# Fused attention and two expert layers in fp32: zero-operand matmuls ahead of the first scores, two items in plain fp32, and routing in batches of 8, 4, 4 and 8 tiles

## The chip, the cores and the metric

The kernel runs on one core of a Trainium2 chip. Times are device microseconds of that core for one whole execution. The engines are named as the profile names them: PE is TensorE (PEld its weight loads), DVE is VectorE, ACT is ScalarE, POOL is GpSimd, SP is SyncE, and a name with a q behind it (SPq) is the engine's sequencer as it issues a DMA.

## What is computed

Three stages in a row, all inputs and outputs fp32.

```
attention:  4 batches x 8 heads x 768 tokens, head size 64; each chunk of 32 queries sees 8 memory
            keys and a window of 16 + 32 + 8 keys:   a = softmax(q k^T / 8),  out = a v
experts:    x [3072, 512];  logits = x @ w_gate + modality_bias[modality_id];  e = argmax(logits)
            out[token] = softmax(logits)[e] * (relu(x @ w1[e]) @ w2[e])        8 experts, 512-1024-512
dense:      h = x @ w_in [512, 2048];  g = h if h > 0 else exp(h) - 1;  out = g @ w_out [2048, 512]
```

With these inputs only three experts get tokens: 283, 1284 and 1505, which is 3 + 11 + 12 = 26 items of 128 tokens.

## The kernel before, in words

**Attention.** The loop goes over 24 tiles of 128 tokens. For tile g PE computes the scores of tile g+1 (`score`, L553), turns the probabilities of tile g (L563), turns the output of tile g-1 (`turn_x`, L572), computes the gate logits of tile g-2 (`gate`, L584) and the outputs of tile g (L596). DVE takes the row maximum (L1024), subtracts it (L1028) and divides (L1043); ACT takes the exponential and copies what PE turned. SP loads `qk` (L349) and `v` (L355) of a tile into one of four buffers in `W_plain`. Those buffers hold zeros between the values, which POOL (L410 to L414) and DVE (L992 to L996) write once at the start. PE begins when POOL's constants are there (L543).

**Routing.** `ROUTES` cuts the 24 tiles into four batches. Behind the last tile of a batch, DVE picks the experts (`choose`), PE counts the ranks (`ranks_in`, L605), DVE computes the slots (`place`, L1096), and POOL scatters each tile's rows to the DRAM tensor `xs` with an indirect DMA (L446). `x` has 12 buffers, so the division of tile g waits for the scatter of tile g-12. After the batch `FIRST_ROUTE`, which ends with tile 15, `pick_first` takes the expert with the most tokens so far. SP then loads its `w1` (L361, two pieces of 1 MB), waits until all 16 tiles are scattered, loads the rows of the first two items from `xs` (L366) and then `w2` (L368).

**The seam.** Items are blocks of 128 tokens of one expert. Everywhere but in attention an fp32 product is made of three fp32r matmuls: each operand is split into a high part (ACT rounds it) and a low part (DVE subtracts). Items 0 and 1 follow the attention directly: ACT makes the high weights (`high_w`, L872) and DVE the low ones (`low_w`, L1140) piece by piece, `layer1_first` (L653 to L656) starts on the high ones, and later items use `layer1` (L665 to L667) and `layer2` (L681 to L683). `turn_rows` (L637) and `turn_h` (L674) turn the operands. Behind the last routing batch DVE works out the tables of all items (L1176 on), SP pads the eight regions of `xs` (L384, eight DMAs) and waits for them and for every scatter before it loads the rows of item 2 (L374). Weights of later experts are split by POOL (`split`, L476 and L478) while PE works on the items.

**Dense stage.** The last stage runs from about 470 us on and is not touched.

Each engine runs its own queue in program order; what stands in it is written out by hand and tied together by semaphores.

## Time and profile before

| | us |
|---|---|
| median of 3 runs | 1027.1 |
| lowest and highest | 1021.13 and 1027.73 |
| the profiled execution | 1019.07 |
| its span, first to last instruction | 1017.5 |
| mean granted TensorE clock | 0.991 of full |

All shares, positions and durations below come from the profiled execution; its span leaves out 1.57 us around it. It is shorter than each of the three timed runs, by 8.0 us against their median.

### The profile page before, as it was taken

The page shows a single profiled execution, that of the slowest core. Times are in us where ns is not written, and L with a number is a line of the kernel's source. Part 1 is how long each engine was busy: PE and PEld are TensorE (multiplying, and loading weights), DVE is VectorE, ACT ScalarE, POOL GpSimd, SP SyncE. Part 2 cuts the span into 40 slices and gives each one's busy share as a digit, 9 for nine tenths or more (in the row PEclk, how much of TensorE's full clock was granted, in tenths as well). Part 3 has the DMA queues.
Part 4 walks back from the last instruction along what each step waited for, and adds up shares of the span by engine and source line. Part 5 has one row for each costly group of instructions (what it writes and reads, how often), then busy time and mean ns, then how long its engine had stood idle before and what let it go on. Part 6 is the DMA issues. An engine that isn't in the chain of part 4 may idle for free.

```text
span 1017.5 us, 16466 instructions
## 1 busy us (share of the span) xinstructions
PE 978.1 (96%) x5904; PEld 804.1 (79%) x5905; DVE 401.3 (39%) x698; ACT 325.0 (32%) x554; POOL 176.3 (17%) x124
## 2 busy tenths in 40 slices
PE   5999878999999999999999999999999999999996
PEld 4988756888888888877888888888888888888885
DVE  5667671222222222224443444434343443434332
ACT  2443332222222222232333333333333333333331
POOL 4032329000281910037000100100010000001001
PEclk9999889999999999999999999999999999999999
DMA  7999774311133521203010101100110100001001
GB/s 283 317 324 325 263 228 135 124 41 41 41 124 124 162 85 45 89 25 131 1 42 1 42 1 42 42 1 1 41 41 0 41 9 32 0 0 42 1 1 41
DMA packets 30286, 84.73 MB, mean 83 GB/s; under 512 B 4512, under 2 KB 4512, under 8 KB 30240
## 3 DMA queue, kind: packets, MB, share of 16 engines
q1 hardware_dynamic: 17488, 47.83, 14.3%
q0 software_dynamic: 8192, 29.39, 8.5%
q10 hardware_dynamic: 4560, 6.88, 1.8%
q8 instruction: 31, 0.51, 0.2%
q14 instruction: 15, 0.12, 0.0%
HBM read 62.54 MB, written 21.54 MB: 83 GB/s over the span
## 4 chain that ended last, share of the span: by engine, by line
PE 93%; DVE 2%; ACT 1%; DMA 1%; issue 1%; SPq 0%; POOLq 0%; DVEq 0%; ACTq 0%
PE duo L793 9%; PE duo L794 9%; PE duo L795 9%; PE solo L681 5%; PE solo L683 5%; PE solo L682 5%; PE duo L665 5%; PE duo L667 5%; PE duo L666 5%; PE solo L801 4%; PE solo L803 4%; PE duo L801 4%; PE solo L802 4%; PE duo L803 4%; PE duo L802 4%; PE duo L674 2%
## 5 line engine op out<-in xcount | busy, mean ns | idle before, releaser
L793 PE MATMUL duo<-mem_r,W 128*128 128x512 f32 x384 | 153.5, 400 | 0.1
L794 PE MATMUL duo<-mem_r,W 128*128 128x512 f32 x384 | 151.8, 395 | 0.0
L795 PE MATMUL duo<-mem_r,W 128*128 128x512 f32 x384 | 151.0, 393 | 0.0
L971 ACT ACTIVATE mem<-mem 128x512 f32<-128x512 f32 x96 | 60.7, 632 | 268.1 <-DVE mem L1305 268.1
L1308 DVE SCALAR_TENSOR_TENSOR mem<-duo,mem 128x512 f32<-128x512 f32 x96 | 66.3, 691 | 130.7 <-ACT mem L973 130.7
L525 POOL DMA_INDIRECT out<-staging,mem x24 | 23.2, 966 | 510.6 <-DVE staging L1296 507.3
L1305 DVE TENSOR_SCALAR mem<-duo 128x512 f32<-128x512 f32 x96 | 66.3, 691 | 112.8 <-PE duo L795 112.1
L1310 DVE TENSOR_TENSOR mem_r<-mem,mem_r 128x512 fp32r<-128x512 f32 x96 | 69.5, 724 | 66.9 <-ACT mem_r L975 66.9
L681 PE MATMUL solo<-W,mem_r 128*128 (+1 forms) x208 | 84.9, 408 | 4.9 <-issue 4.9
L665 PE MATMUL duo<-W,mem_r 128*128 (+1 forms) x200 | 81.7, 409 | 6.9 <-DVE mem_r L1146 6.9
L795 PEld LDWEIGHTS duo<-mem_r,W 128*128 128x128 f32 x384 | 72.1, 188 | 17.4
L793 PEld LDWEIGHTS duo<-mem_r,W 128*128 128x128 f32 x384 | 72.4, 189 | 16.9 <-issue 0.7
L794 PEld LDWEIGHTS duo<-mem_r,W 128*128 128x128 f32 x384 | 72.5, 189 | 15.5
L975 ACT ACTIVATE mem_r<-mem 128x512 fp32r<-128x512 f32 x96 | 60.7, 632 | 72.6 <-DVE mem L1308 72.6
L683 PE MATMUL solo<-W,mem_r 128*128 (+1 forms) x208 | 82.8, 398 | 0.0
L682 PE MATMUL solo<-W,mem_r 128*128 (+1 forms) x208 | 82.7, 398 | 0.0
L667 PE MATMUL duo<-W,mem_r 128*128 (+1 forms) x200 | 79.6, 398 | 0.0
L666 PE MATMUL duo<-W,mem_r 128*128 (+1 forms) x200 | 79.6, 398 | 0.0
L801 PE MATMUL solo<-W,mem_r 128*128 128x512 f32 x192 | 76.4, 398 | 0.0
L801 PE MATMUL duo<-W,mem_r 128*128 128x512 f32 x192 | 75.6, 394 | 0.2
L803 PE MATMUL duo<-W,mem_r 128*128 128x512 f32 x192 | 75.7, 394 | 0.0
L803 PE MATMUL solo<-W,mem_r 128*128 128x512 f32 x192 | 75.5, 393 | 0.0
(193 smaller groups left out, 1506.6 us busy)
## 6 DMA issues: line engine op xcount, KB each, us to landing
W_plain<-in_qk SPq DMA_DIRECT2D x48, 312.0 KB, 5.2
W_plain<-in_v SPq DMA_DIRECT2D x48, 260.0 KB, 4.3
staging<-in_moe_w POOLq DMA_DIRECT2D x8, 1024.0 KB, 6.9
mem<-xs SPq DMA_DIRECT2D x27, 257.0 KB, 2.8
ys<-mem ACTq DMA_DIRECT2D x26, 256.5 KB, 3.8
mem<-ys SPq DMA_DIRECT2D x6, 1026.0 KB, 5.3
W_plain<-in_moe_w SPq DMA_DIRECT2D x4, 1024.0 KB, 11.5
staging<-in_moe_w_in POOLq DMA_DIRECT2D x4, 1024.0 KB, 7.2
```

Of the source, the lines that this page charges most:

```text
L665: nc.tensor.matmul(psH[:, n, :], xh[j][:, kk, :], w_high, start=(kk == 0), stop=False)
L666: nc.tensor.matmul(psH[:, n, :], xh[j][:, kk, :], w_low, start=False, stop=False)
L667: done = nc.tensor.matmul(psH[:, n, :], xl[j][:, kk, :], w_high, start=False, stop=(kk == KD - 1))
L681: nc.tensor.matmul(psY[j][:, :], hh[:, kk, :], w_high, start=(kk == 0), stop=False)
L682: nc.tensor.matmul(psY[j][:, :], hh[:, kk, :], w_low, start=False, stop=False)
L683: done = nc.tensor.matmul(psY[j][:, :], hl[:, kk, :], w_high, start=False, stop=(kk == KF - 1))
L793: nc.tensor.matmul(psA[f % 2], w_in_at(0, kk, f), gxh[j][:, kk, :], start=(kk == 0), stop=False)
L794: nc.tensor.matmul(psA[f % 2], w_in_at(0, kk, f), gxl[j][:, kk, :], start=False, stop=False)
L795: done = nc.tensor.matmul(psA[f % 2], w_in_at(1, kk, f), gxh[j][:, kk, :], start=False, stop=(kk == KD - 1))
L801: nc.tensor.matmul(psR[t], gh[f % 4][:, rows_t], w_out_at(0, f), start=(f == 0), stop=False)
L802: nc.tensor.matmul(psR[t], gh[f % 4][:, rows_t], w_out_at(1, f), start=False, stop=False)
L803: return nc.tensor.matmul(psR[t], gl[f % 4][:, rows_t], w_out_at(0, f), start=False, stop=(f == KF2 - 1))
```

## The change

Three things are changed together.

1. PE no longer waits for POOL's constants at its start. It first runs nine matmuls on a zeroed part of `probs[1]` (`keep_warm`), then the scores of tile 0, then eight more of the same. The zeros of buffer 0 are written half by POOL and half by DVE, each with its own semaphores, and come first on DVE. The exponentials of tile 1, which overwrite the zeros, wait for the matmuls.
2. Items 0 and 1 use plain fp32 matmuls on the unsplit weights: `w1` is loaded into the two staging buffers, `w2` into `W_plain` where the attention's buffers were, which makes it wait for the outputs of tile 21. The split weights of this expert are still made, but are needed only from item 2 on, and `high_w` and `low_w` stand later in the queues of ACT and DVE. POOL's use of the staging buffers waits for the plain matmuls and for the splits.
3. The routing batches are 8, 4, 4 and 8 tiles instead of 8, 8, 4 and 4. The first expert is still picked from 16 tiles, one step earlier in DVE's queue; the counting matmul moves into `ranks_in`.

The functions `layer1_first` and `count` are gone. The diff, cut to its core:

```diff
+WARM, WARM_BETWEEN = 9, 8
...
-ROUTES = ((0, 8), (8, 8), (16, 4), (20, 4))
+ROUTES = ((0, 8), (8, 4), (12, 4), (16, 8))
...
-FIRST_ROUTE = 1
+FIRST_ROUTE = 2
...
+        hp = [Area(mem, a.at + F * j, X_AT).take(KF, P) for j in range(2)]
+        xp = [Area(mem, B_AT + KD * P * j, A_AT).take(KD, P) for j in range(2)]
...
-            return raw[n // PIECES][:, at:at + PIECE]
+            return staging[n][:, :] if n < PIECES else W_plain[:, at:at + PIECE]
...
                 for h in range(2):
+                    if g == 0:
+                        sp.wait_ge(side_zero[h], 1)
+                    elif g < NBUF and h == 0:
+                        sp.wait_ge(keys_zero[j], 2)
                     sp.dma_start(qk_in[j][h:P:2, K_COLS * h:K_COLS * h + K_PITCH], qk[g, HD * h:HD * h + HD]).then_inc(qk_loaded[j], 16)
...
+            sp.wait_ge(summed, N_TILES - NBUF + 2)
...
-            for h in range(2):
-                nc.gpsimd.memset(v_win[0][:, h, :], 0.0).then_inc(values_zero[0], 1)
+            nc.gpsimd.memset(probs[1].rearrange("p r k h -> p (r k h)"), 0.0).then_inc(warm_zero, 1)
+            nc.gpsimd.memset(key_sides(0)[1], 0.0).then_inc(side_zero[1], 1)
+            nc.gpsimd.memset(v_win[0][:, 1, :], 0.0).then_inc(value_zero[1], 1)
...
+                    pool.wait_ge(layer2_done, FIRST_ITEMS + 1)
...
+            pool.wait_ge(h_done, 2 * FIRST_ITEMS + 1)
+            pool.wait_ge(split_done, PIECES)
...
-            pe.wait_ge(pool_consts, 4)
+            pe.wait_ge(warm_zero, 1)
+
+            def keep_warm(n):
+
+                for _ in range(n):
+                    done = nc.tensor.matmul(psXT[:, 0:P], probs[1][:, 0, :, :].rearrange("p k h -> p (k h)"),
+                                            probs[1][:, 1, :, :].rearrange("p k h -> p (k h)"), start=True, stop=True)
+                done.then_inc(pe_warm, 1)
...
-                nc.tensor.matmul(rk_ps, ones, earlier[:, :, 0:R_MAX], start=False, stop=True).then_inc(ranked, 1)
-
-            def count(b):
-
-                pe.wait_ge(slots_ready, b + 1)
-                nc.tensor.matmul(n_ps, ones, chosen[:, :, 0], start=True, stop=True).then_inc(counted, 1)
-
+                done = nc.tensor.matmul(rk_ps, ones, earlier[:, :, 0:R_MAX], start=False, stop=True)
+                if b == FIRST_ROUTE or b == N_ROUTES - 1:
+                    done = nc.tensor.matmul(n_ps, ones, earlier[:, :, R_MAX], start=True, stop=True)
+                done.then_inc(ranked, 1)
+
+            keep_warm(WARM)
             score(0)
+            keep_warm(WARM_BETWEEN)
+            pe.wait_ge(pool_consts, 4)
...
-            turn_x(N_TILES - 1)
             gate(N_TILES - 2)
...
+            def layer1_plain(j, n, part):
+
+                pe.wait_ge(first_staged[part], 16)
+                for k in range(KD // PIECES):
+                    kk = KD // PIECES * part + k
+                    done = nc.tensor.matmul(psH[:, n, :], xp[j][:, kk, :], first_raw(part)[:, F * k + BANK * n:F * k + BANK * n + BANK],
+                                            start=(kk == 0), stop=(kk == KD - 1))
+                return done
+
+            def layer2_plain(j, part):
+
+                pe.wait_ge(first_staged[PIECES + part], 16)
+                for k in range(KF // PIECES):
+                    kk = KF // PIECES * part + k
+                    done = nc.tensor.matmul(psY[j][:, :], hp[j][:, kk, :], first_raw(PIECES + part)[:, D * k:D * k + D],
+                                            start=(kk == 0), stop=(kk == KF - 1))
+                return done
...
             turn_rows(0, 0, 0)
+            turn_x(N_TILES - 1)
+            pe.wait_ge(xh_ready, 1)
+            layer1_plain(0, 0, 0)
             gate(N_TILES - 1)
-            pe.wait_ge(xh_ready, 1)
-            pe.wait_ge(xl_ready, 1)
-            pe.wait_ge(split_high, 1)
-            layer1_first(0, 0)
+            layer1_plain(0, 0, 1).then_inc(h_done, 1)
+            turn_rows(1, 1, 0)
+            layer1_plain(0, 1, 0)
             ranks_in(N_ROUTES - 1)
-            pe.wait_ge(split_high, 2)
-            layer1_first(1, 0)
-            pe.wait_ge(split_done, 1)
-            layer1_first(0, 1)
-            count(N_ROUTES - 1)
-            pe.wait_ge(split_done, 2)
-            layer1_first(1, 1, last=True)
-            turn_rows(1, 1, 0)
+            layer1_plain(0, 1, 1).then_inc(h_done, 1)
             pe.wait_ge(xh_ready, 2)
-            pe.wait_ge(xl_ready, 2)
             pe.wait_ge(h_ready, 1)
-            layer1(1, RANK, 0)
+            layer1_plain(1, 0, 0)
+            layer1_plain(1, 0, 1).then_inc(h_done, 1)
             turn_h(0, 0)
-            layer1(1, RANK, 1)
-            layer2(0, 0, 0)
+            layer1_plain(1, 1, 0)
+            layer1_plain(1, 1, 1).then_inc(h_done, 1)
+            pe.wait_ge(hh_ready, 1)
+            layer2_plain(0, 0)
             turn_h(1, 1)
-            layer2(1, 1, 0)
+            layer2_plain(0, 1).then_inc(layer2_done, 1)
+            pe.wait_ge(hh_ready, 2)
+            pe.wait_ge(rows_known, 1)
+            layer2_plain(1, 0)
             turn_rows(2, 0, 1)
+            layer2_plain(1, 1).then_inc(layer2_done, 1)
...
+                if g == 1:
+                    act.wait_ge(pe_warm, 2)
...
+            def plain_x(i):
+                act.wait_ge(rows_turned, i + 1)
+                nc.scalar.activation(xp[i].rearrange("p k s -> p (k s)"), psX0[:, :], ACT.Copy).then_inc(xh_ready, 1)
+                nc.scalar.activation(tags[:, 2 * i:2 * i + 2], rows[i][:, D:ROW], ACT.Copy).then_inc(tags_ready, 1)
+            def plain_h(i):
+                act.wait_ge(h_turned, i + 1)
+                nc.scalar.activation(hp[i].rearrange("p k s -> p (k s)"), psHT[:, :, :].rearrange("p b c -> p (b c)"), ACT.Copy).then_inc(hh_ready, 1)
...
+            plain_x(0)
             copy_xT(N_TILES - 1)
-
-
-            high_x(0, 0)
+            plain_x(1)
+            weigh(N_ROUTES - 1)
+            relu(0, 0, 0)
             high_w(0)
-            weigh(N_ROUTES - 1)
+            relu(0, 0, 1)
             high_w(1)
-            relu(0, 0, 0)
+            relu(1, 1, 0)
+            plain_h(0)
+            relu(1, 1, 1)
             high_w(2)
-            relu(0, 0, 1)
-            high_x(1, 1)
+            plain_h(1)
             high_w(3)
-            relu(1, 1, 0)
-            high_h(0)
-            relu(1, 1, 1)
-            high_h(1)
             high_x(2, 0)
...
+            nc.vector.memset(key_sides(0)[0], 0.0).then_inc(side_zero[0], 1)
+            nc.vector.memset(v_win[0][:, 0, :], 0.0).then_inc(value_zero[0], 1)
...
+                if g_ == FIRST_AT:
+                    pick_first()
                 sums(g_)
...
-            low_w(0)
             take_ranks(N_ROUTES - 1)
             place(N_ROUTES - 1)
-            low_w(1)
...
-            low_w(2)
-            low_w(3)
-            low_h(0)
+            low_w(0)
+            low_w(1)
...
+            low_w(2)
...
             take_y(0, 0)
+            low_w(3)
             low_x(2, 0)
             low_x(3, 1)
             take_y(1, 1)
```

**PE at the start of the program, before, as the queue has it.** Rows are a line, an operation and its operands; a row with x15 stands for 15 more of the kind. `solo1` is where the zero matmuls write, `duo0` holds the scores, `solo0` the turned probabilities, `duo1` the outputs.

```order
L553 MATMUL duo0<-W_plain0 32x128 [waits qk_loaded0,pool_consts]
L553 MATMUL duo0<-W_plain0 32x128 x15
L553 MATMUL duo0<-W_plain0 32x128 [waits qk_loaded1]
L553 MATMUL duo0<-W_plain0 32x128 x15
L563 MATMUL solo0<-mem 128x128 [waits probs_ready]
L563 MATMUL solo0<-mem 128x128 x3
L596 MATMUL duo1<-W_plain0,mem 32x130 [waits probsT_ready,v_loaded0]
L596 MATMUL duo1<-W_plain0,mem 32x130 x15
```

**PE at the same place, changed.**

```order
L564 MATMUL solo1<-mem 128x128 [waits warm_zero]
L564 MATMUL solo1<-mem 128x128 x8
L576 MATMUL duo0<-W_plain0 32x128 [waits qk_loaded0]
L576 MATMUL duo0<-W_plain0 32x128 x15
L564 MATMUL solo1<-mem 128x128 x8
L576 MATMUL duo0<-W_plain0 32x128 [waits qk_loaded1,pool_consts]
L576 MATMUL duo0<-W_plain0 32x128 x15
L586 MATMUL solo0<-mem 128x128 [waits probs_ready]
L586 MATMUL solo0<-mem 128x128 x3
```

Nine zero matmuls stand ahead of the first scores and eight behind them, and the wait for the constants is now at the second scores.

**PE at the seam, before**, from the last turn of the attention to the first matmuls of item 0. `solo1` is the turned `x`, `solo0` the turned rows of item 0, `solo2` the gate logits, `duo0` layer 1.

```order
L572 MATMUL solo1<-mem 128x128 [waits xT_ready,x_ready]
L572 MATMUL solo1<-mem 128x128 x3
L584 MATMUL solo2<-mem 128x8 [waits xT_ready]
L584 MATMUL solo2<-mem 128x8 x3
L637 MATMUL solo0<-mem 128x128 [waits rows_loaded0]
L637 MATMUL solo0<-mem 128x128 x3
L584 MATMUL solo2<-mem 128x8 [waits xT_ready]
L584 MATMUL solo2<-mem 128x8 x3
L655 MATMUL duo0<-W,mem_r 128x512 [waits split_high,xl_ready,xh_ready]
L656 MATMUL duo0<-W,mem_r 128x512
L655 MATMUL duo0<-W,mem_r 128x512
L656 MATMUL duo0<-W,mem_r 128x512
```

**PE at the seam, changed.**

```order
L607 MATMUL solo2<-mem 128x8 [waits xT_ready]
L607 MATMUL solo2<-mem 128x8 x3
L660 MATMUL solo0<-mem 128x128 [waits rows_loaded0]
L660 MATMUL solo0<-mem 128x128 x3
L595 MATMUL solo1<-mem 128x128 [waits xT_ready,x_ready]
L595 MATMUL solo1<-mem 128x128 x3
L674 MATMUL duo0<-staging0,mem 128x512 [waits first_staged0,xh_ready]
L674 MATMUL duo0<-staging0,mem 128x512
L607 MATMUL solo2<-mem 128x8 [waits xT_ready]
L607 MATMUL solo2<-mem 128x8 x3
L674 MATMUL duo0<-staging1,mem 128x512 [waits first_staged1]
L674 MATMUL duo0<-staging1,mem 128x512
```

The rows of item 0 are turned ahead of the last turn of `x`, layer 1 reads `staging` and waits only for the loaded piece and ACT's copy, and the gate of the last tile stands between two of its pieces.

**PE at the end of item 1, changed** (before, item 2's rows are turned behind all of layer 2, and layer 2 waits for split weights). `solo1` takes the rows of item 2.

```order
L683 MATMUL solo0<-W_plain0,mem 128x512 [waits first_staged2,hh_ready]
L683 MATMUL solo0<-W_plain0,mem 128x512 x3
L701 MATMUL duo1<-mem 128x128 [waits h_ready]
L701 MATMUL duo1<-mem 128x128 x7
L683 MATMUL solo0<-W_plain0,mem 128x512 [waits first_staged3]
L683 MATMUL solo0<-W_plain0,mem 128x512 x3
L683 MATMUL solo2<-W_plain0,mem 128x512 [waits first_staged2,rows_known,hh_ready]
L683 MATMUL solo2<-W_plain0,mem 128x512 x3
L660 MATMUL solo1<-mem 128x128 [waits rows_loaded0,xl_ready]
L660 MATMUL solo1<-mem 128x128 x3
L683 MATMUL solo2<-W_plain0,mem 128x512 [waits first_staged3]
L683 MATMUL solo2<-W_plain0,mem 128x512 x3
```

The turn of item 2's rows, which waits for `rows_loaded0`, now stands ahead of the second half of item 1's layer 2, and a wait for the item table (`rows_known`) stands ahead of the first half.

## Rows read from the trace of the kernel before

**Rows 1.** The profile's page: PE's busy time, and the chain that ended last by engine.
```profile
PE 978.1 (96%) x5904; PEld 804.1 (79%) x5905; DVE 401.3 (39%) x698; ACT 325.0 (32%) x554; POOL 176.3 (17%) x124
PE 93%; DVE 2%; ACT 1%; DMA 1%; issue 1%; SPq 0%; POOLq 0%; DVEq 0%; ACTq 0%
```

**Rows 2.** The chain that ended last, first 23 us: start, duration, what.
```profile
6.06 5.38 DMA W_plain<-in_qk
11.48 1.94 PE duo L553 x32
...
15.24 1.96 PE duo L596 x32
...
20.48 1.09 PE duo L596 x32
21.58 0.87 PE duo L553 x32
```

**Rows 3.** The timeline of all engines, first 4 us: start, duration, what, idle before.
```profile
0.97 1.86 POOL L410 MEMSET W_plain<- 128x1040 f32 x2 [0.29 <-POOLq L1370]
...
1.41 1.45 DVE L992 MEMSET W_plain<- 128x736 f32 x2 [0.22 <-DVE mem L990]
...
2.88 1.22 SPq L349 DMA_DIRECT2D W_plain<-in_qk  x2
```

**Rows 4.** The timeline near the end of the attention: first weights, a division.
```profile
97.89 1.02 SPq L361 DMA_DIRECT2D W_plain<-in_moe_w  x2
...
99.83 0.69 DVE L1043 TENSOR_TENSOR mem<-duo,mem 128x512 f32<-128x512 f32 x1 [0.68 <-DMA xs<-mem]
```

**Rows 5.** PE's timeline over the seam, rows with a wait, and the turns.
```profile
113.42 0.66 PE L572 MATMUL solo<-mem 128*128 128x128 f32 x4 [1.32 <-DVE mem L1043]
...
148.60 0.47 PE L681 MATMUL solo<-W,mem_r 128*128 128x512 f32 x1 [2.42 <-issue]
...
158.09 0.50 PE L665 MATMUL duo<-W,mem_r 128*128 x1 [1.68 <-DVE mem_r L1146]
...
166.20 0.50 PE L665 MATMUL duo<-W,mem_r 128*128 x1 [1.81 <-DVE mem_r L1146]
```

**Rows 6.** The chain that ended last: `gate` (L584), `turn_h` twice, an item apart, `turn_rows` (L637).
```profile
110.28 0.79 PE solo L584 x8
...
169.26 0.87 PE duo L674 x8
172.92 0.44 PE solo L637 x4
...
181.82 0.87 PE duo L674 x8
```

**Rows 7.** Windows: busy time and (instructions) of each engine, PEclk, DMA share, GB/s.
```profile
115.00:121.50 6.50, 5.34 (x20) 4.60 (x19) 4.58 (x13) 4.40 (x5) 0.44 (x1) 0.50 1.01 315
...
149.00:153.00 4.00, 4.00 (x12) 3.11 (x11) 3.59 (x9) 0.00 (x0) 2.49 (x2) 0.57 0.80 329
```

**Rows 8.** The timeline: last ranks, last scatter batch, pads, load of item 2's rows.
```profile
121.99 0.39 PE L606 MATMUL solo<-mem 128*128 128x64 f32 x2
...
123.67 2.29 DVE L1140 TENSOR_TENSOR W<-W_plain,W 128x2048 fp32r<-128x2048 f32 x1
...
123.91 2.88 POOL L446 DMA_INDIRECT xs<-mem  x1 [8.47 <-DVE mem L1096]
...
126.95 9.34 SPq L384 DMA_DIRECT2D xs<-mem  x8
127.10 0.96 POOL L446 DMA_INDIRECT xs<-mem  x1 [0.30 <-issue]
```

**Rows 9.** Queries by line, from issue to landing: `xs` loads (L374), scatters (L446).
```profile
L374 SPq DMA_DIRECT2D mem<-xs x4: 338/353/360, 141.5 to 166.1; - x4
...
DMA to landing us min/median/max: 3.0/4.7/7.7
...
DMA to landing us min/median/max: 5.1/8.1/9.7
```

64 lines of the change are left out of this document (24 added, 40 removed).

## The prediction

> **What bounds the kernel now.** I read the page first. PE is busy for 978.1 us of the 1017.5 and makes 93% of the chain that ended last [rows 1], so only two things can move the time: less work on PE, or fewer places in which PE waits or runs at its lower clock. The diff touches the start and the stretch between attention and items, so I read the chain there. At the start the first 32 score instructions on the chain take 1.94 us, and later ones 0.87 us; the outputs take 1.96 and later 1.09 [rows 2]: PE runs at half speed until about 19 us. At the seam PE turns the last `x` at 113.42 and begins layer 1 of item 2 at 158.09 and of item 3 at 166.20 [rows 5]. From 166 us on PE is never short of work: the items follow each other 12.56 us apart [rows 6]. So what is gained by the time layer 1 of item 2 begins is kept to the end, if nothing behind it is late. I take the whole change as the shift of that one start, in the time of the profile of before.
>
> **Part A, the start.** The first `qk` load is issued at 2.88, behind 1.45 us of DVE memsets over both halves [rows 3]. With a half on DVE and a half on POOL it can go at about 1.9, and the load of tile 1 goes some 0.95 us earlier too, since fewer zeros stand ahead of it. That load takes 5.38 us and lands when the second scores start, at 11.48 [rows 2]; now it would land at about 10.5. POOL begins its memsets at 0.97 and does 1040 columns in 0.93 us [rows 3], so the 512 zero columns are there at 1.5, and PE starts then instead of at the first load. Nine matmuls of 128 columns at half clock cost some 0.43 us each (below, a plain matmul of 512 columns is put at 0.87 at full clock; a quarter of that doubled), which is 3.9 us, ending at 5.4. The scores of tile 0 follow at about 6.7, and eight more zero matmuls behind them. If the clock is up by then, these take 1.7 us and are done at 9.3, ahead of the load. If it is not, they take 3.5 us, the scores before them 1.9, and the second scores start at 12.1, or 0.6 later than before, but at full clock.
> From the second scores at 11.48 to the second outputs at 20.48 the chain before takes 9.0 us [rows 2]: two copies of ACT with their handing over, an estimated 1.5, and 7.5 of PE. At full clock PE's part would be half, 3.7 less; I take 3.4, as the clock rises shortly before the end of it. So the late case gains 3.4 - 0.6 = 2.8 us, and the early one 3.4 + 1.0 = 4.4, of which I take back 0.4, as DVE, with the bias work in its queue, then becomes the one that PE waits for. I take the middle, **3.5 us**. The bounds are 4.4 and, should zeros leave the clock where it is, a loss of 0.6.
>
> **Part B, the batches.** Three routing batches still fall inside the loop, so their cost on DVE and PE is paid three times as before, at other tiles. The 0.68 us that DVE waits for a scatter at 99.83 [rows 4] goes, because tile 20 now needs a scatter of the batch that ends with tile 11, long done. Picking the first expert is the same work, moved ahead of one division. Its `w1` is loaded about 2 us earlier than 97.89 [rows 4]; it is hidden either way, since PE wants it after 113. The rows of items 0 and 1 wait for 4 scatters instead of 8, at 1.27 us a piece (0.96 and 0.30 idle, [rows 8]), so they are there 5 us earlier and also hidden. I take **0.7 us**, between 0 and 2.
>
> **Part C, the seam, PE's work.** A product of three fp32r matmuls costs 3 x 0.234 = 0.70 us, from (12.56 - 0.87 - 0.44) / 48 for an item [rows 6]. A plain fp32 matmul of 512 columns isn't in the trace. The nearest is a score matmul, 128 columns wide onto one strip of 32 rows: 16 of them are 32 instructions in the profile and take 0.87 us [rows 2], or 54 ns for an instruction. Four neighbours write four different strips. If all four strips run at once, each strip has 4 matmuls in 0.87 us, so one takes 0.217 us, which scales to 0.87 us for 512 columns. If only two ran at once it would be half, 0.43 us. So the price lies between 0.43 and 0.87. I take 0.87, as the code changes the strip with each matmul and I see nothing that would make one strip wait for another.
> The Trainium skill says in "FP8 and Floating Point Precision", TensorE Precision Notes, that true fp32 makes four passes through the array; four passes of 512 columns at 2.4 GHz would be an estimate of 0.85 us. By that rule the plain form is slower on PE than the three matmuls it replaces, by 0.15 us for each product, and speaks against this part of the change. By the lower bound it would be faster by 0.27.
> Two items have 32 such products, so PE's work grows by 32 x 0.17 = 5.4 us. What goes in exchange are the waits. Between 113.42 and 158.09 lie 44.7 us. The matmuls of two items need 96 x 0.234 = 22.5 of them; turning three sets of rows, two of `h` and the `x` takes 3 x 0.44 + 2 x 0.87 + 0.45 = 3.5; two gates and the ranks 2.2 [rows 6]. So 16.5 us are waits (2.42 and 1.68 among them, [rows 5]) and half clock (0.50 and 0.57 of full in two stretches, [rows 7]).
>
> **Part C, the new schedule.** One gate and the turn of item 0's rows now fit into the 1.32 us for which PE waits ahead of 113.42 [rows 5]. From 113.42, with nothing late: `x` 0.45, 4 products 3.5, gate 0.8, rows 0.45, 4 products with ranks 3.5 + 0.9, and so on: 32 products make 27.8, all turns ahead of item 2 make 0.45 + 2 x 0.44 + 2 x 0.87 = 3.1, gate and ranks 1.7. That is 32.6 us, which ends at 146.0. ACT's copies (0.6 us) and its two copies of `h` (1.03) each have another product beside them, and no split weight is on the way. DVE and ACT still make these, four times 2.3 and 1.9 us, behind the tables; by my count the last is done at about 147, and `xl` of item 2 behind it.
> The new wait is at the turn of item 2's rows, which PE reaches 4 products (3.5 us) before the end, at 142. These rows need all pads and all scatters. Ranks were counted at 121.99 and the first scatter issued at 123.91 [rows 8]; the new order counts them at about 121.3, as the last batch's logits come two products later but nothing else is in the way. The scatters then start at 122.9, and there are 8 instead of 4: the last is issued at 122.9 + 7 x 1.27 = 131.8 and lands 8.1 us later (5.1 to 9.7, [rows 9]), at 140. But a DVE operation of 2.29 us on the weights beside a scatter made it last 2.88 instead of 0.96 [rows 8], and two such operations now stand behind the tables, where scatters still run; 2 x 1.9 puts the landing at 143.8 at the most. The pads, 9.34 us of issues [rows 8], start 3 us earlier than at 126.95 and are out of the way at 139. So the load goes at 140 to 143.8, say 142, and takes 3.0 to 4.7 us [rows 9]. PE has the rows at 146, turns them, and does its last 3.5 us. Layer 1 of item 2 begins at 150, against 158.09: **8.1 us** gained. With all early it is 146.5 (11.6 us gained), with all late 153 (5 us).
> The skill's "GPSIMD Engine Reference", Specifications, says that GpSimd's way into SBUF is shared with VectorE and contended for by operations with two SBUF inputs, as these are. The trace agrees, with its 2.88 us.
> POOL's first split now waits for layer 2 of item 1. Its expert is needed at item 12 at the earliest, so some 100 us cover it. SP's wait for the outputs of tile 21 is over when the rows of item 0 are loaded. ACT's new wait at tile 1 is over before its input comes, or costs what the late case of part A has.
>
> **Sum.** 3.5 + 0.7 + 8.1 = 12.3 us. The profiled execution goes from 1019.1 to 1006.8. It lies 8.0 us below the median of the timed runs, and I expect the shift, not the offset, to change: 1027.1 - 12.3 = **1014.8**.
>
> **The rivals.**
> *Item 2's rows are the bound.* All scatters and pads late, layer 1 of item 2 at 153 or a little later, the gain 5.0 + 4.2 = 9.2: 1017.9. For it speak 16 transfers where there were 12, and two long DVE operations beside them; against it, that half of them had landed before in time.
> *The zeros don't lift the clock, or only late.* Part A gives 0 instead of 3.5: 1018.3. For it: before, PE had worked from 11.48 with short pauses and ran at full clock only at about 19 [rows 2]. Against it: the zero matmuls fill the pauses.
> *A plain matmul costs 0.43.* PE's work falls by 32 x 0.44 = 14 us, but item 2's rows arrive at 146 all the same, and only the 1.8 us behind them shrink: layer 1 of item 2 at about 148, and the time 1013.
> *The half clock comes with the plain matmuls (slower).* In 115 to 121.5 the clock was at half while layer 1 of item 0 ran [rows 7]. At half clock a product costs 1.74 us. If PE enters the seam at half clock and is held there, each product loses 0.87 us; 14 of the 32 eat the 12.3 us, from there on the change is slower, and with all 32 it is 1014.8 + 27.8 = 1042.6. Against it: PE has no pause longer than 1.3 us in the new order, and before, the clock fell behind waits.
>
> **How the numbers follow.** Forecast 0.58, rows late 0.15, zeros without effect 0.14, cheap plain matmuls 0.07, half clock 0.06. Within 1% (10.3 us, about what a measurement of this kernel can tell from no change, as the three runs spread over 6.6) lie the second and third case and a fifth of the forecast, plus a little of the last: 0.37. Faster by more is 0.59, slower 0.04. The range goes from all bounds early, 1027.1 - 4.4 - 2 - 11.6 = 1009, less 3 for the spread of the runs, to the two late cases together (1021.4), with nothing above: 1006 to 1022.
>
> **What would show it.** Right: scores of 0.9 us from 12 us on; plain matmuls of 0.43 us an instruction, two to a product; PE busy without a pause from 112 to about 138; a wait of 2 to 6 us at the turn of item 2's rows; the item loop at 12.5 us. Wrong: a granted clock under 1 in that stretch, a wait of PE for DVE's `xl` or for `split_done` ahead of item 2, or an item loop that waits for POOL's later split.

## The result, and the profile after

| | median of timed runs, us | lowest and highest | runs |
|---|---|---|---|
| before | 1022.17 | 1018.04 and 1027.73 | 14 |
| changed | 1017.23 | 1013.33 and 1023.88 | 14 |

The ratio is 0.9942 with a 95% interval of [0.9927, 0.9957]. On 1022.17 us that is 5.9 us less (4.4 to 7.5); the medians differ by 4.9. The forecast was 12.3 us less: the sign was right, the size about twice too large. The 1014.8 comes nearer to 1017.23 than the gain does, because the three runs it was taken from had a median of 1027.1 and all fourteen have 1022.2.

The profiled execution took 1016.76 us, with a span of 1015.2 and a mean granted clock of 0.991. It is 2.3 us shorter than the one of before, which lay 3.1 us under the median of its kernel. The page, to set beside [rows 1]:

```profile
PE 986.2 (97%) x5906; PEld 801.3 (79%) x5907; DVE 396.2 (39%) x692; ACT 325.8 (32%) x554; POOL 177.1 (17%) x125
PE 91%; DMA 3%; DVE 2%; issue 1%; POOL 1%; ACT 1%; SPq 0%; POOLq 0%; DVEq 0%; ACTq 0%
```

PE works 8.1 us more. On the chain PE has gone from 93% to 91%, DMA from 1% to 3% and POOL has appeared: some of the end now hangs on transfers, and the later rows show which.

**The start.** PE's timeline of the changed kernel (start, duration, what, and in brackets what ended the idle time before it), for [rows 2]:

```profile
1.55 4.21 PE L564 MATMUL solo<-mem 128*128 128x128 f32 x18 [1.55 <-POOL mem L419]
6.46 1.94 PE L576 MATMUL duo<-W_plain 128*32 128x128 f32 x32 [0.70 <-DMA W_plain<-in_qk]
8.33 3.20 PE L564 MATMUL solo<-mem 128*128 128x128 f32 x16
11.46 1.08 PE L576 MATMUL duo<-W_plain 128*32 128x128 f32 x32
```

The second scores take 1.08 us, where the first took 1.94. The chain of the changed kernel from the outputs of the second tile to those of the tenth:

```profile
17.58 1.02 PE duo L619 x32
19.03 0.55 issue
...
26.42 1.03 issue
...
49.65 1.07 PE duo L619 x32
```

and the same outputs in the kernel before, those of the second tile at 20.48 [rows 2] and those of the tenth here:

```profile
50.36 1.07 PE duo L596 x32
```

The lead is 2.9 us at 17.58 and 0.7 at 49.65. Between them stand two pauses of PE for which the profile shows no releaser ("issue"), 1.58 of the 2.2 us that are lost. At the last outputs of the attention the lead is 2.0 us again (109.05 against 111.07): the kernel before has such pauses too, but later (0.48, 0.55 and 0.40 us between 79 and 100 us).

**The seam.** PE's timeline of the changed kernel from the last turn of `x` on, for [rows 5]. L674 and L683 are the plain products of layers 1 and 2, L660 turns rows, L692 is layer 1 of items 2 and 3.

```profile
111.39 0.60 PE L595 MATMUL solo<-mem 128*128 128x128 f32 x4
112.24 1.99 PE L674 MATMUL duo<-staging,mem 128*128 128x512 f32 x4 [0.25 <-ACT mem L911]
...
128.95 3.60 PE L683 MATMUL solo<-W_plain,mem 128*128 128x512 f32 x8
132.39 1.04 PE L701 MATMUL duo<-mem 128*128 128x128 f32 x8
133.26 7.03 PE L683 MATMUL solo<-W_plain,mem 128*128 128x512 f32 x16
147.16 1.08 PE L660 MATMUL solo<-mem 128*128 128x128 f32 x4 [6.87 <-DMA mem<-xs]
148.04 4.93 PE L683 MATMUL solo<-W_plain,mem 128*128 128x512 f32 x8
152.41 0.80 PE L692 MATMUL duo<-W,mem_r 128*128 x1
...
160.89 0.75 PE L692 MATMUL duo<-W,mem_r 128*128 x1 [1.91 <-DVE mem_r L1183]
```

The timeline has no wait of PE between 112.24 and 140.2. Then it stands 6.87 us for the rows of item 2. Layer 1 of item 2 begins at 152.41, 5.7 us ahead of the 158.09 of [rows 5]; item 3 at 160.89, 5.3 ahead. Windows over that wait, over what follows it, and in item 3, with columns as in [rows 7]:

```profile
140.20:147.10 6.90, 0.09 (x1) 0.00 (x0) 2.95 (x2) 0.00 (x0) 0.00 (x0) 0.77 0.91 345
147.10:153.00 5.90, 5.84 (x13) 3.12 (x14) 0.69 (x1) 0.90 (x3) 0.00 (x0) 0.69 0.35 77
161.00:165.00 4.00, 4.00 (x11) 3.15 (x12) 0.05 (x1) 0.20 (x1) 3.90 (x3) 0.58 0.75 220
```

During the wait the DMA engines are 0.91 busy and move 2.4 MB (345 GB/s for 6.9 us). The loads of the rows of items 2 and 3 are 0.5 MB of that, and the first is issued only at 142.03; the engines are busy, but mostly with other data. Behind it the granted clock is 0.69 of full on average, so part of the stretch runs at the lower level of 1.2 GHz.

**What PE waits for.** The timelines of POOL and of SP in the changed kernel, for [rows 8]:

```profile
121.14 0.96 POOL L457 DMA_INDIRECT xs<-mem  x1 [23.79 <-DVE mem L1134]
...
127.66 2.27 POOL L457 DMA_INDIRECT xs<-mem  x1 [0.30 <-issue]
130.24 1.90 POOL L457 DMA_INDIRECT xs<-mem  x1 [0.30 <-issue]
132.44 1.08 POOL L457 DMA_INDIRECT xs<-mem  x1 [0.30 <-issue]
136.82 1.53 POOL L465 DMA_DIRECT2D staging<-in_moe_w  x2 [3.31 <-issue]
153.34 1.90 POOL L488 TENSOR_SCALAR W<-staging 128x2048 fp32r<-128x2048 f32 x1 [14.99 <-PE solo L683]
```
```profile
121.98 10.10 SPq L394 DMA_DIRECT2D xs<-mem  x8
```

and the chain over the same time:

```profile
132.44 8.60 DMA xs<-mem
...
142.03 5.00 DMA mem<-xs
147.16 1.08 PE solo L660 x4
148.24 4.73 PE solo L683 x8
...
165.51 0.87 PE duo L701 x8
```

The last of eight scatters goes out at 132.44 and lands at 141.04, the load of item 2's rows follows at 142.03 and takes 5.00 us. At 136.82, between the two, stand two loads of 1 MB each (L465, `stage`), the first `w1` pieces of the next expert. POOL does not touch them until 153.34, after 14.99 us of waiting for PE. In the kernel before the same loads went out behind the row load (141.5, [rows 9]), as POOL's timeline has it:

```profile
144.88 1.53 POOL L454 DMA_DIRECT2D staging<-in_moe_w  x2 [14.29 <-issue]
```

At the first `turn_h` of the item loop, 165.51 against 169.26 [rows 6], the lead is 3.8 us, and at the end 2.3. After item 2's start the changed profile needs 1015.2 - 152.41 = 862.8 us, the one before 859.4, and the experiments' between 859.3 and 863.2. The one before is near the lowest, so the 2.3 us of the two profiles may understate the gain. Of the 5.7 us at the start of item 2, 1.6 are lost between item 3's first product and its `turn_h`, in the stretch at 0.58; before, the granted clock there was 1.00 (166 to 170 us). That 5.7 lies so near the 5.9 of the timed runs is therefore in part chance.

### The profile page after: what moved, and what is told of

It reads as the page before. It is cut to its first block, busy times and chain, and to the rows that moved or that the text cites. A ratio compares the mean times of both kernels' runs of the same rounds, so it can differ in the third digit from the quotient of the medians.

```text
span 1015.2 us, 16470 instructions
## 1 busy us (share of the span) xinstructions
PE 986.2 (97%) x5906; PEld 801.3 (79%) x5907; DVE 396.2 (39%) x692; ACT 325.8 (32%) x554; POOL 177.1 (17%) x125
## 4 chain that ended last, share of the span: by engine, by line
PE 91%; DMA 3%; DVE 2%; issue 1%; POOL 1%; ACT 1%; SPq 0%; POOLq 0%; DVEq 0%; ACTq 0%
PE duo L822 9%; PE duo L821 9%; PE duo L823 9%; PE solo L708 4%; PE duo L692 4%; PE duo L693 4%; PE solo L710 4%; PE duo L694 4%; PE solo L709 4%; PE solo L829 4%; PE solo L831 4%; PE solo L830 4%; PE duo L829 4%; PE duo L831 4%; PE duo L830 4%; PE duo L701 2%
## 5 line engine op out<-in xcount | busy, mean ns | idle before, releaser
L708 PE MATMUL solo<-W,mem_r 128*128 x192 | 78.6, 409 | 2.3 <-issue 2.3
L692 PE MATMUL duo<-W,mem_r 128*128 x192 | 78.9, 411 | 1.9 <-DVE mem_r L1183 1.9
L693 PE MATMUL duo<-W,mem_r 128*128 x192 | 76.4, 398 | 0.0
L709 PE MATMUL solo<-W,mem_r 128*128 x192 | 76.4, 398 | 0.0
L694 PE MATMUL duo<-W,mem_r 128*128 x192 | 76.4, 398 | 0.0
L710 PE MATMUL solo<-W,mem_r 128*128 x192 | 76.4, 398 | 0.0
```

The lines of the kernel that those rows point to most:

```text
L692: nc.tensor.matmul(psH[:, n, :], xh[j][:, kk, :], w_high, start=(kk == 0), stop=False)
L693: nc.tensor.matmul(psH[:, n, :], xh[j][:, kk, :], w_low, start=False, stop=False)
L694: done = nc.tensor.matmul(psH[:, n, :], xl[j][:, kk, :], w_high, start=False, stop=(kk == KD - 1))
L708: nc.tensor.matmul(psY[j][:, :], hh[:, kk, :], w_high, start=(kk == 0), stop=False)
L709: nc.tensor.matmul(psY[j][:, :], hh[:, kk, :], w_low, start=False, stop=False)
L710: done = nc.tensor.matmul(psY[j][:, :], hl[:, kk, :], w_high, start=False, stop=(kk == KF - 1))
```

## The experiments

Ratios are of the timed runs to the kernel before, run beside them on the same chip. The third column is the time in the profiled execution at which layer 1 of item 2 begins.

| run | ratio and interval | item 2 | median, us |
|---|---|---|---|
| changed | 0.9942 [0.9927, 0.9957] | 152.41 | 1017.23 |
| start_only | 0.9989 [0.9971, 1.0006] | 159.74 | 1022.03 |
| batches_only | 0.9980 [0.9960, 1.0000] | 157.51 | 1021.39 |
| plain_only | 0.9937 [0.9918, 0.9956] | 152.60 | 1015.34 |
| old_batches (start and plain) | 0.9891 [0.9866, 0.9916] | 148.74 | 1011.58 |
| turn_last | 0.9909 [0.9885, 0.9933] | 146.30 | 1013.26 |
| filled_wait | 0.9928 [0.9908, 0.9948] | 152.11 | 1014.40 |
| splits_later | 0.9947 [0.9928, 0.9965] | 149.88 | 1016.28 |
| old_batches_order | 0.9920 [0.9899, 0.9942] | 150.89 | 1013.34 |
| weights_later | 0.9874 [0.9853, 0.9896] | 149.08 | 1011.78 |
| both_later | 0.9885 [0.9862, 0.9907] | 149.52 | 1011.24 |
| old_batches_fill | 0.9928 [0.9903, 0.9953] | 155.11 | 1017.16 |
| old_batches_fill_weights | 0.9917 [0.9897, 0.9937] | 150.96 | 1015.37 |

### One part at a time

Four kernels take the change apart. `start_only` adds the zero matmuls and the halved zeros to the kernel before, `plain_only` adds the plain fp32 items, `batches_only` this:

```diff
-ROUTES = ((0, 8), (8, 8), (16, 4), (20, 4))
+ROUTES = ((0, 8), (8, 4), (12, 4), (16, 8))
```

and `old_batches` is the changed kernel with those lines the other way round.

> The kernel before with the change's first part alone: nine zero matmuls ahead of the first scores, eight behind them, and the zeros of buffer 0 written half by POOL and half by DVE. In the changed kernel's trace the second outputs begin at 17.6 us, where they begin at 20.5 before, yet at the tenth tile the lead is down to 0.7 us, since PE has two pauses of 0.55 and 1.03 us in which the profile shows nothing that it waits for. Theory one: these pauses belong to the earlier start (the program's instructions reach PE no sooner than before), so this kernel has them too and keeps only 0.7 us of 2.9: 0.5 to 1 us faster than before. Theory two: they are accidents of one execution, and the kernel is 2.5 to 3 us faster.

> The kernel before with the routing batches of 8, 4, 4 and 8 tiles and nothing else of the change. Layer 1 of item 2 begins at 158.1 us before. Theory one (the last batch's eight scatters set when item 2's rows come): the load of these rows, at 141.5 us before, is issued 3 to 4 us later, but PE wants them only at 155.8 in this kernel, so the time is the same within 1 us. Theory two (the larger last batch costs nothing even in the load): load at 141.5, time the same or up to 1 us faster. The load's time tells them apart, not the whole.

> The kernel before with the change's second part alone (items 0 and 1 in plain fp32), batches and start as before. Measured so far: the start alone 1.1 us faster than before, the batches alone 2.0, all three 5.9, the start with plain fp32 but the old batches 11.1. Theory one (plain fp32 brings nearly all, and the new batches take half of it back only beside it, since only then does PE wait for item 2's rows): 9 to 10.5 us faster than before. Theory two (the gain of the old batches needs the early start): 5 to 7 us faster.

> The changed kernel with the batches of before, 8, 8, 4 and 4 tiles. In the changed kernel PE waits 6.9 us for item 2's rows, whose load goes at 142.0, just behind the last of eight scatters. Theory one (the eight scatters are the bound): with four in the last batch the load goes when the pads have landed, at 138 to 139, and the wait falls to 3 to 4 us: 2.5 to 4 us faster than the changed kernel, 8 to 9 us faster than before. Theory two (DMA as a whole or the pads are the bound): the load still goes at 141 to 142 and the time is the changed kernel's, 5 us faster than before.

Alone the start is worth 1.1 us (interval -0.6 to 3.0), the batches 2.0 (0 to 4), the plain items 6.4 (4.5 to 8.4). Start and plain items together are worth 11.1 us (8.6 to 13.7), and all three only 5.9 (4.4 to 7.5). So beside plain items the new batches cost about 5 us, with ratio intervals that do not touch. The start seems worth 4.7 beside plain items (11.1 - 6.4) and 1.1 alone; with intervals of this width the two values do not contradict each other strongly, and I leave the difference open. The clock at the seam may be part of it. A window of `plain_only`:

```profile
108.00:121.40 13.40, 12.81 (x71) 9.99 (x72) 2.75 (x10) 3.01 (x6) 3.84 (x4) 0.50 0.79 259
```

PE is at half clock for all of it, behind a wait of 1.51 us at 108.59. With the start added (`old_batches`) the granted clock is 0.57 over 4 us, from 113 to 117, and 1.00 after that. By estimate, from half of PE's busy time in the two stretches, that is 6.4 us lost against some 1.7. These are single executions, and no run shows what sets the difference.

Where the batches cost is in the traces. PE, POOL and SP with the old batches:

```profile
112.79 0.66 PE L660 MATMUL solo<-mem 128*128 128x128 f32 x4 [2.66 <-DMA mem<-xs]
...
143.42 0.60 PE L660 MATMUL solo<-mem 128*128 128x128 f32 x4
...
148.74 0.50 PE L692 MATMUL duo<-W,mem_r 128*128 x1 [1.28 <-DVE mem_r L1183]
```
```profile
128.22 1.16 POOL L457 DMA_INDIRECT xs<-mem  x1 [0.30 <-issue]
140.06 1.53 POOL L465 DMA_DIRECT2D staging<-in_moe_w  x2 [10.67 <-issue]
```
```profile
139.33 17.69 SPq L384 DMA_DIRECT2D mem<-xs  x4
```

The last batch is 4 scatters and the last goes out at 128.22, not at 132.44. The row load starts at 139.33, ahead of the weights' loads at 140.06, and PE turns the rows at 143.42 without a wait. It pays 2.66 us earlier, for the rows of item 0, which the old batches deliver later: they remove the 6.87 us wait and bring back a shorter one. This run changes two things for the rows of item 2, the number of scatters ahead of their load and whether the weights' loads go out before or behind it; the next section takes up the second by itself. With `batches_only` the row load is also late, at 144.18 against 141.5, but there PE comes to these rows only at 155.23, so it costs nothing. That is why the batches do no harm alone and cost time beside plain items.

### The wait at item 2's rows: cause and price

`turn_last` lets PE finish its work first, `filled_wait` gives it work in the wait:

```diff
 layer2_plain(1, 0)
-turn_rows(2, 0, 1)
 layer2_plain(1, 1).then_inc(layer2_done, 1)
+turn_rows(2, 0, 1)
```
```diff
 layer2_plain(1, 0)
+for _ in range(28):
+    nc.tensor.matmul(psHT[:, 0, 0:P], ident, ident, start=True, stop=True)
 turn_rows(2, 0, 1)
```

> The changed kernel with the turn of item 2's rows behind all of item 1's layer 2, instead of ahead of its second half. PE reaches the turn 3.5 us later and so waits 3.4 us instead of 6.9; the copies of ACT and DVE behind the turn (1.9 us) then lie open. Theory one (the wait costs what the schedule says, and the clock falls behind a wait of 7 us but not behind one of 3.4): layer 1 of item 2 at 149.5 to 150.5 instead of 152.4, 2 to 3 us faster than the changed kernel. Theory two (order makes no difference, as the open 1.9 us and a clock that falls all the same eat it): within 0.7 us of the changed kernel.

> The changed kernel with 28 plain matmuls of 128 columns on the identity in PE's queue ahead of the turn of item 2's rows, about 6 us of work in a wait of 6.9. Their results are not used. Theory one (the wait costs a second time, through the clock: granted clock 0.69 in the 5.9 us behind it and 0.58 in 161 to 165 us): the second half of item 1's layer 2 falls from 4.7 to 3.5 us, layer 1 of item 3 runs at full clock, and the kernel is 1.3 to 2.8 us faster than the changed one. Theory two (the clock has other reasons): same within 0.7 us, or slower where the filling reaches past the landing.

PE's rows at that place, with the turn last and with the wait filled:

```profile
143.99 0.63 PE L660 MATMUL solo<-mem 128*128 128x128 f32 x4 [3.11 <-DMA mem<-xs]
146.30 0.79 PE L692 MATMUL duo<-W,mem_r 128*128 x1 [1.68 <-DVE mem_r L1183]
```
```profile
148.61 0.63 PE L660 MATMUL solo<-mem 128*128 128x128 f32 x4 [1.82 <-DMA mem<-xs]
```

With its last four products ahead of the wait PE waits 3.11 us instead of 6.87. The time is 3.4 us under the changed kernel's by the ratios, with intervals that overlap slightly. The clock fell behind this shorter wait as well (granted 0.57 from 144 to 148 us), which the first theory of that run had ruled out. With the wait filled, the four products behind it run at full clock again (granted 1.00; 3.60 us instead of 4.93), but item 3 still has a stretch at 0.62 behind a wait of 1.81 us, and the rows are no earlier: they are turned 36.1 us after the first product instead of 34.9, since their load took 7.04 us. By the ratios it is 1.4 us faster than the changed kernel, inside the intervals. So the half clock behind the wait is a smaller part; the wait itself is the larger.

Three runs ask what makes the rows late. `splits_later` takes two long DVE operations away from POOL's scatters; `weights_later` holds the 2 MB of weights back; `both_later` does both.

```diff
-            low_w(0)
-            low_w(1)
 ...
             nc.vector.tensor_copy(rank_end, rk_end).then_inc(ends_known, 1)
+            low_w(0)
+            low_w(1)
             low_w(2)
```
```diff
             pool.wait_ge(h_done, 2 * FIRST_ITEMS + 1)
             pool.wait_ge(split_done, PIECES)
+            pool.wait_ge(rows_loaded[0], 32)
```

> The changed kernel with DVE's first two low_w moved behind the second part of its tables, so that they no longer run beside POOL's scatters. Two of the eight scatters took 2.27 and 1.90 us instead of 0.96 in the changed kernel, and the last one was issued at 132.4. Theory one (the last scatter's landing sets the load of item 2's rows): last scatter issued at about 130, load at 139.5 to 140 instead of 142.0, 2 to 2.5 us faster than the changed kernel, more where the clock stays up. Theory two (the transfers themselves are the bound, DMA being full): load still at 141.5 or later, same time.

> The changed kernel with one wait more on GpSimd: the first two 1 MB loads of the next expert's w1 (issued at 136.8 in the changed kernel's profile, while item 2's scatters and its row load are in flight) go out only when item 2's rows have landed. GpSimd's first split of them waits until 153.3 for PE anyway, so the delay by itself costs nothing. Theory one: these 2 MB take the DMA engines from the scatters' landings and from the row load, which took 5.0 us where the median load takes 2.7. Then the load lands in about 2.7 to 3.0, the last scatter lands up to 2 us earlier, PE waits 3 to 5 us in place of 6.9, and the time is 2 to 4 us below the changed kernel's (about 1013 to 1015, ratio to before 0.990 to 0.992). Theory two: the landings are long of themselves (address work of GpSimd and the pads queued on SyncE): load and wait stay within 1 us of 5.0 and 6.9, and the ratio stays at 0.994.

> The changed kernel with both moves: VectorE's first two splits of the first expert's weights behind the second part of the table (as in the kernel with later splits, where GpSimd's last scatter was issued at 127.15 in place of 132.44 and nothing was won), and the next expert's w1 loads held until item 2's rows have landed (which alone gave a ratio of 0.987). Theory one: with later splits alone nothing was won because the 2 MB of w1, issued at 133.9 there, took the DMA engines from the landings of pads and scatters; with them held the earlier scatters count: item 2's row load is issued about 28 us after the first product (29.8 in the changed kernel, 28.9 with the w1 loads held), lands in about 2.8, PE waits 1 to 2.5 us there in place of 3.7, and the time is 1 to 2 us below that of the w1 loads held alone (about 1010, ratio 0.985 to 0.986). Theory two: SyncE's eight pads, issued over 10 us and landing last, set the load's start: it comes no earlier against the first product than with the w1 loads held alone, and the ratio stays 0.987 within 0.002.

With later splits, PE at item 2's rows and POOL's last scatter and weights' loads:

```profile
144.05 1.09 PE L660 MATMUL solo<-mem 128*128 128x128 f32 x4 [6.82 <-DMA mem<-xs]
```
```profile
127.15 0.96 POOL L457 DMA_INDIRECT xs<-mem  x1 [0.30 <-issue]
133.90 1.54 POOL L465 DMA_DIRECT2D staging<-in_moe_w  x2 [5.79 <-issue]
```

The scatters of 2.27 and 1.90 us are gone and the last one goes out 2.2 us earlier, measured from the first product at 109.18 (18.0 us, against 20.2). Nothing is won: the wait is 6.82 and the ratio that of the change. Issuing the scatters is not what bounds the rows.

With the weights held, the chain, POOL and PE:

```profile
132.30 7.71 DMA xs<-mem
...
141.00 2.75 DMA mem<-xs
```
```profile
145.22 1.53 POOL L465 DMA_DIRECT2D staging<-in_moe_w  x2 [11.84 <-DVE W L1179]
150.97 1.89 POOL L488 TENSOR_SCALAR W<-staging 128x2048 fp32r<-128x2048 f32 x1 [4.22 <-DMA staging<-in_moe_w]
```
```profile
143.88 0.63 PE L661 MATMUL solo<-mem 128*128 128x128 f32 x4 [3.73 <-DMA mem<-xs]
```

The last scatter lands in 7.71 us, not 8.60, and the row load in 2.75, not 5.00. From the first product (112.10) PE turns the rows 31.8 us later instead of 34.9: 0.9 from the scatter's landing and 2.25 from the load make these 3.1. Whether both repeat is seen in the six kernels with eight scatters and plain items (us; the first two columns count from the first product):

| run | 1 MB loads issued | row load issued | row load takes |
|---|---|---|---|
| changed | 24.6 | 29.8 | 5.00 |
| splits_later | 24.7 | 30.3 | 4.41 |
| turn_last | 24.6 | 28.5 | 6.02 |
| filled_wait | 24.6 | 29.0 | 7.04 |
| weights_later | 33.1 | 28.9 | 2.75 |
| both_later | 33.3 | 29.2 | 2.62 |

The load does repeat: 4.41 to 7.04 us with the 1 MB loads ahead of it, 2.62 and 2.75 without. The 0.9 does not: with the 1 MB loads in flight the row load was issued as early (28.5 and 29.0) in two other kernels, whose last scatters took 7.25 and 7.74 us to land. So the 0.9 may be chance of the execution. POOL's split begins at 150.97, earlier than the 153.34 of the change, so holding the loads costs nothing. The ratio falls from 0.9942 to 0.9874, intervals well apart. That would be 7 us; the two profiles differ by 3.5, and the trace accounts for about 3 of them. The ratio rests on four runs, so I take about 3 as explained and the rest as open. With one wait added, and the same split in all six kernels, it is shown that these transfers lengthen the load of the rows; that they delay the scatters is not.

`both_later` is equal to that within the intervals (0.9885), as its second theory had it: the row load is issued 29.2 us after the first product, and 28.9 without the moved splits. What holds the rest of the wait, 3.9 us, are then the landings of the scatters and of SP's eight pads. They are 16 transfers of 257 KB at most, 4.1 MB, and between 121 and 133 us of the changed kernel the DMA engines are 0.87 busy. The chain of `both_later`:

```profile
132.54 8.45 DMA xs<-mem
...
141.74 2.62 DMA mem<-xs
```

The transfer at 132.54 is the last pad (SP's chain rows lead to it; the last scatter went out at 130.52), and in `splits_later` it is a pad too. With the scatters issued earlier, the last pad has taken their place as what lands last. A kernel with fewer or earlier pads was not tried.

### Two tries at a better version

`old_batches_order` moves the last turn of `x` and the last gate ahead of the wait for item 0's rows. `old_batches_fill` puts 24 matmuls of the identity there, and `old_batches_fill_weights` holds the weights as well.

```diff
-turn_rows(0, 0, 0)
 turn_x(N_TILES - 1)
+gate(N_TILES - 1)
+turn_rows(0, 0, 0)
```
```diff
+fill(24)
 turn_rows(0, 0, 0)
```

> The changed kernel with the batches of before and, on top, the last x turned and its gate computed ahead of the turn of item 0's rows. With the old batches alone PE waited 2.66 us for these rows and had x and the gate behind that wait. Theory one (they fit into the wait, 0.45 + 0.8 us, and the ranks, tables and pads come as much earlier): 1 to 1.5 us faster than with the old batches alone, some 12 us faster than before. Theory two (the rows are no longer late on most executions, or x itself is then the wait): within 0.5 us of it.

> The changed kernel with the old batches of 8, 8, 4 and 4 tiles, and 24 matmuls of the identity (into the bank that item 0's turned rows are written to next) ahead of item 0's turn, where PE waited 2.66 us for the rows and then had a granted clock of 0.79 between 113 and 121. Theory one: the half clock behind a wait costs as much as a wait does; with the wait filled the clock stays near 1.00 there, layer 1 of item 2 comes 1 to 1.5 us earlier against the last outputs, and the time is about 1010.5 (ratio about 0.988, against 0.989 without). Theory two: what is won there is waited off at item 2's rows, as in the kernel with filled waits: PE waits there up to 1.5 us, and the time is that of old batches alone, 1011.6.

> Both: old batches, identity matmuls ahead of item 0's turn, and the next expert's w1 loads held until item 2's rows have landed. With old batches those loads were issued at 140.06, behind item 2's row load at 139.33, so theory one expects at most 0.5 us from holding them when nothing waits for the rows, and up to 2 us if the filled wait makes PE early: about 1010 (ratio 0.987 to 0.988). Theory two: no difference from the fill alone, within 0.002 of its ratio.

None helped. With the new order PE's waits at this place are short (0.34, 0.69 and 0.42 us), but its granted clock fell all the same:

```profile
111.00:121.00 10.00, 8.21 (x20) 4.70 (x20) 1.64 (x8) 1.29 (x3) 1.22 (x2) 0.50 0.96 321
```

With the old batches alone it was 0.57 for 4 us. The fill was mis-sized, as PE's timeline with old batches and fill shows:

```profile
113.86 6.93 PE L743 MATMUL solo<-mem 128*128 128x128 f32 x48
```

It takes 6.93 us (5.61 in the kernel with the weights held) in place of a wait of 2.66, so it costs more than it saves: 0.9928 against 0.9891, with intervals that overlap a little. A fill has to be shorter than the wait even at half clock, and between 113 and 121 us this one ran at 0.77 of full. The third run, 0.9917, is within the intervals of the second.

The best versions are then weights_later (0.9874), both_later (0.9885) and old_batches (0.9891), some 11 to 13 us under the kernel before, and not to be told apart.

## Why the prediction was right, and where not

**The direction** was right and for the stated reason: PE bounds the kernel, and waits at the seam were traded for a little more PE work. `plain_only` shows that this part carries the gain: alone it is worth 6.4 us, the whole change 5.9.

**The price of a plain product**, 0.87 us, was right: eight instructions, four products, in 128.95 to 132.39 make 0.86. The chosen bound came from a row on scores in four strips; the other bound, 0.43, was wrong by half. "FP8 and Floating Point Precision" of the Trainium skill, TensorE Precision Notes, with its four passes for true fp32, gives an estimate of 0.85, and the trace agrees.

**Part A** was to gain 3.5 us, 2.8 in the late case. The late case came: the zeros end at 11.53, the scores behind them run at full pace (1.08 us), and the second outputs are 2.9 us earlier. What failed is the sentence that it is kept: 0.7 of it stands at the tenth tile. Pauses of PE of 0.55 and 1.03 us without a releaser took 1.58 of the 2.2; the rest was not traced. `start_only` has such pauses too and no measurable gain. Other executions have fewer in this stretch (one of 0.32 us in `turn_last`). At the last outputs the lead is 2.0 us, of the 4.2 that parts A and B had together. The traces point to a cause. On the instruction queue, the DMA queue that brings the engines' instructions, the changed kernel has 31 transfers of 16 KB, 15 of them between 12 and 112 us. In that stretch the fourteen traces have 26 pauses of PE of 0.3 us or more without a releaser, and each of them ends 1.20 to 1.54 us behind the end of such a transfer; most transfers are followed by no pause. That looks like PE waiting for its instructions, and a PE that starts earlier would meet that sooner, as the first theory of `start_only` has it. No run changed the supply of instructions, so this is argued and not shown.

**Part B** was to gain 0.7 and cost nothing else. Alone that holds (2.0, from 0 to 4). The step that failed is in the sum of part C, where the eight scatters were counted but not set against the old batches: beside plain items the new ones cost about 5 us.

**Part C** was to take 8.1 us. From the last outputs, at 111.07 in the chain before and 109.05 after, to layer 1 of item 2 it went from 47.0 to 43.4 us, 3.7 less. So 4.4 are missing, and each has a row:

- PE's own way was right: it reaches the turn of item 2's rows 28.8 us after the last turn of `x`, predicted 28.6.
- The row load was put at 142 and came at 142.03, but the forecast let it move up with PE's 2.0 us of lead, to 140, and it did not. The scatters started at 121.14, as forecast (122.9 less the lead); the last left at 132.44 and not at 129.8, since two of them ran beside DVE's splits, and took 8.60 to land. That they left late did not matter by itself: in `splits_later` the last left earlier, a pad landed last and the row load was no earlier. The step that failed here is that the landings move with the lead.
- The load took 5.00 us against 4 assumed. These two make the turn 3.1 us late against the forecast (147.16 against 144.0). With the 1 MB loads held (`weights_later`) the turn is 3.1 us earlier, where the forecast had it: 0.9 ahead of the row load, which other runs do not repeat, and 2.25 in it, which they do. The 4 us were the middle of 3.0 to 4.7; the row that they came from goes up to 7.7 [rows 9].
- The turn and four products behind the wait took 5.25 us against 4.0, most of it at half clock (granted 0.51 from 147.1 to 150.8): 1.3 us. The prediction knew that the clock fell behind waits and still priced this stretch at full clock.

In the prediction's words, the failed step is "POOL's first split now waits for layer 2 of item 1 ... some 100 us cover it". That is true of the split. The two loads that POOL issues ahead of it had moved from 144.88, behind the row load, to 136.82, ahead of it, and lengthened the transfer behind them. "Item 2's rows are the bound" was the rival at 1017.9 with a chance of 0.15, and its mechanism is what happened. It priced part C at 5.0 us (layer 1 of item 2 at 153 in the time of the profile before); the 3.7 us measured are less still. That 152.41 lies near 153 is chance, as the trace's figure has the 2.0 us of lead in it.

**The rival with half clock** did not come in the changed kernel: from 112 to 140 all plain products run at 0.43 us an instruction, at a granted clock of 1.00. It did come for a while in two of the experiments, at 0.50 from 108 to 121.4 in `plain_only` and from 111 to 121 in `old_batches_order`, so that it stayed away is not owed to the plain products as such. **Zeros without effect**: wrong for PE's pace, which nearly doubled (scores of 1.08 us for 1.94); open for the time (1.1 us alone, from -0.6 to 3.0). **Kept to the end**: the sentence that what is gained at item 2 is kept did not hold in the profile, where 5.7 us are 3.8 at the first `turn_h`. **The chances**: the terms named for a result within 1% add up to 0.41 and those for more to 0.53, where 0.37 and 0.59 stand. **Sum**: what was mis-sized is the seam by 4.4 and the start with the batches by 2.2 us, which with 5.7 make the 12.3.

## What to carry to other kernels

When a step is moved, follow every DMA that its engine issues around it: a load that nobody needs for 15 us can still lengthen one that everybody waits for, and one wait that held it back shortened that one from 5.00 to 2.75 us. An edit that is neutral alone can cost when another edit takes away what hid it, so measure the parts in pairs, each left out once, and not only alone. A forecast that shifts a whole chain must ask of each transfer on it whether it moves with the shift.

## What the runs showed of the hardware

- A load of 257 KB of rows took 4.41 to 7.04 us in four kernels where two loads of 1 MB had been issued 3.9 to 5.6 us ahead of it, and 2.75 and 2.62 in the two where they were held back.
- A wait of 6.9 us left PE at half clock for the next stretch (0.51 from 147.1 to 150.8 us), and after a wait of 3.73 the clock was 0.59 in the next 4 us. Behind waits of 1.8 to 1.9 us at item 3 it was 0.58 in the changed kernel and 0.62 in `filled_wait`, but 1.00 in `both_later` and in the kernel before.
- POOL's indirect scatter took 2.27 and 1.90 us instead of 0.96 while DVE ran L1178 (126.82 to 131.29, two SBUF inputs). In the kernels with later splits all eight took 0.96 to 1.16. The Trainium skill, "GPSIMD Engine Reference", Specifications, tells of interfaces to SBUF that both share and of contention when VectorE's instruction has two SBUF inputs; these runs agree. Taking the delay away won nothing here (`splits_later`).
- Matmuls of zeros brought PE to its full pace: behind the first 4.21 us of them scores still took 1.94, behind 3.20 more 1.08. The granted clock reads 1.00 in all these stretches, in the kernel before too (11.4 to 21.5 us), so at the start of the program the pace shows in the durations alone.
- All 26 pauses of PE of 0.3 us or more without a releaser between 12 and 112 us, in twelve of the fourteen traces, end 1.20 to 1.54 us behind a 16 KB transfer of the instruction queue.
